# Six weight blocks turned by plain fp32 products instead of split operands

### What does this kernel compute?

```python
X = np.fft.fft(np.fft.fft(x, axis=1), axis=2).real        # x: (2, 3008, 256)
x = X.reshape(6016, 256)
gate = 1.0 / (1.0 + np.exp(-(x @ w_gate)))                # 256 x 1536
x = gate * (x @ w_val) @ w_out                            # 1536 x 256
h = x @ w_in                                              # 256 x 2048
out = (h * np.cos(h)) @ w_out2                            # 2048 x 256
```

### What was edited?

The block and the table are no longer split. Each turn multiplies the raw fp32 table by the raw fp32 block, two products of 512 columns (one for each half of the depth) for each of the two accumulators. That is 4 products a block where there were 12. The buffers `wh`, `wl` and `dhl` go, and the waits on them go to the turns' own semaphore `w_done`; the four pieces of blanking on GpSimd become two whole ones. The split of the turned result stays.

```diff
+    turns = draw[:, :].rearrange("p (h n) -> p h n", h=HALVES)
...
         def load_w(i):
             if i >= 4:
-                sp.wait_ge(w_lo, i - 3)
+                sp.wait_ge(w_done, 2 * i - 6)
...
             if i == M:
-                pool.wait_ge(w_lo, 4)
+                pool.wait_ge(w_done, 8)
                 pool.wait_ge(sums, 4)
...
-        def split_w(i):
-            act.wait_ge(w_in[i % 4], 16 * (i // 4) + 16)
-            if i >= 2:
-                act.wait_ge(w_done, 2 * i - 2)
-            nc.scalar.activation(wh[i % 2], wraw[i % 4][:, :], ACT.Copy).then_inc(w_hi, 1)
...
-        def split_w(i):
-            dve.wait_ge(w_hi, i + 1)
-            nc.vector.tensor_tensor(wl[i % 2], wraw[i % 4][:, :], wh[i % 2].bitcast(F32), ALU.subtract).then_inc(w_lo, 1)
...
         def turn(i):
-            s = i % 2
-            wh_, wl_ = (v[s].rearrange("p (h n) -> p h n", h=HALVES) for v in (wh, wl))
-            pe.wait_ge(w_lo, i + 1)
+            if i == 0:
+                pe.wait_ge(d_in, 16)
+                pe.wait_ge(w0_in, 16)
+            else:
+                pe.wait_ge(w_in[i % 4], 16 * (i // 4) + 16)
             for n in range(2):
-                cols = slice(n * P, n * P + P)
                 if i >= 2:
                     pe.wait_ge(wt_lo, 2 * i - 3 + n)
-                bank = banks[2 * s + n]
                 for h in range(HALVES):
-                    nc.tensor.matmul(bank[:, :], dh_[:, h, cols], wh_[:, h, :], start=h == 0, stop=False)
-                    nc.tensor.matmul(bank[:, :], dh_[:, h, cols], wl_[:, h, :], start=False, stop=False)
-                    last = nc.tensor.matmul(bank[:, :], dl_[:, h, cols], wh_[:, h, :], start=False, stop=h == HALVES - 1)
-                last.then_inc(w_done, 1)
+                    if i == 0 and h:
+                        pe.wait_ge(w_in[0], 16)
+                    done = nc.tensor.matmul(banks[2 * (i % 2) + n][:, :], turns[:, h, n * P:n * P + P], wraw[i % 4][:, h * WCOL:(h + 1) * WCOL],
+                                            start=h == 0, stop=h == HALVES - 1)
+                done.then_inc(w_done, 1)
                 if n == 0 and i:
                     turn_rest(i - 1)
...
-        first_turn()
+        turn(0)
```

More of the change, by code:

```diff
@@ L89, in build @@
     draw = put("draw", R + 28464, [HALVES * CW])
-    dhl = put("dhl", R + 30720, [2, HALVES, CW], F32R)
     nyq_row = put("nyq_row", R + 30720, [2, UK])
@@ L99, in build @@
     WB = R + 19392 + M * 4 * UK
-    HOLE = BK + 6
     wraw = [put("wraw0", 0, [WC]), put("wraw1", SP_, [WC]), put("wraw2", WB, [WC]), put("wraw3", WB + WC, [WC])]
-    wh = [ph[:, HOLE:HOLE + WC], qh[:, HOLE:HOLE + WC]]
-    wl = [pl[:, HOLE:HOLE + WC], ql[:, HOLE:HOLE + WC]]
     nyq = put("nyq", R, [PAIRS])
@@ L128, in build @@
     banks = [top.enter_context(nc.psum_tensor(f"bank{i}", [P, 512], F32)) for i in range(8)]
-    dh_, dl_ = dhl[:, 0, :, :], dhl[:, 1, :, :]
+    turns = draw[:, :].rearrange("p (h n) -> p h n", h=HALVES)
     PX, QX, PH, QH = banks[4:8]
@@ L156, in build @@
     odd_in, ev_in = [sem(f"odd_in{m}") for m in range(M)], [sem(f"ev_in{i}") for i in range(2 * M)]
-    w0_in, w0_hi, w0_lo = sem("w0_in"), sem("w0_hi"), sem("w0_lo")
-    zeros, blank, d_hi, d_lo, w_hi, w_lo = sem("zeros"), sem("blank"), sem("d_hi"), sem("d_lo"), sem("w_hi"), sem("w_lo")
+    w0_in = sem("w0_in")
+    zeros, blank = sem("zeros"), sem("blank")
     w_done, w_rest, wt_hi, wt_lo = (sem(n) for n in ("w_done", "w_rest", "wt_hi", "wt_lo"))
@@ L370, in _ @@
         pool.dma_start(ident[:, :], ident_in).then_inc(id_in, 16)
-        for i, (t, cols) in enumerate(((qh, slice(0, HOLE)), (ql, slice(0, HOLE)), (qh, slice(HOLE + WC, PAIRS)), (ql, slice(HOLE + WC, PAIRS)))):
-            nc.gpsimd.memset(t[96:P, cols].bitcast(F32), 0.0).then_inc(blank, 1)
+        for i, t in enumerate((qh, ql)):
+            nc.gpsimd.memset(t[96:P, :].bitcast(F32), 0.0).then_inc(blank, 1)
             pool.wait_ge(blank, 1 + i)
@@ L526, in odd_hi @@
                     act.wait_ge(f_out, 4 * b + 2 * q + i)
-                    act.wait_ge(blank, 4 + 2 * b)
+                    act.wait_ge(blank, 2)
                     nc.scalar.activation(dst[rows(q), col(b, u)], fbuf[rows(q), q, i, :], ACT.Copy).then_inc(o_hi, 1)
@@ L532, in even_hi @@
             act.wait_ge(e_done, 4 * b + n + 1)
-            act.wait_ge(w_lo, WCH)
-            act.wait_ge(blank, 4 + 2 * b)
+            act.wait_ge(w_done, 2 * WCH)
+            act.wait_ge(blank, 2)
             nc.scalar.activation((ph, qh)[q][rows(q), col(b, 1 + u)], EV[2 * u + q][rows(q), 0:FU[1 + u]], ACT.Copy).then_inc(e_hi, 1)
@@ L549, in _ @@
         nc.scalar.activation(scrap[:, 0:4], scrap[:, 4:8], ACT.Sigmoid)
[L550 to L556, removed]
         turned_hi(0)
-        split_w(2)
         turned_hi(1, (0,))
@@ L561, in _ @@
         turned_hi(1, (1,))
-        split_w(3)
         odd_x_hi(0)
@@ L567, in _ @@
         turned_hi(2, (1,))
-        split_w(4)
         turned_hi(3, (0,))
@@ L573, in _ @@
         even_x_hi(1)
-        split_w(5)
         turned_hi(4, (0,))
@@ L843, in odd_rest @@
                 dve.wait_ge(o_hi, 4 * b + 2 * q + i)
-                dve.wait_ge(w_lo, WCH)
                 nc.vector.tensor_tensor(lo[rows(q), col(b, u)], fbuf[rows(q), q, i, :], hi[rows(q), col(b, u)].bitcast(F32), ALU.subtract).then_inc(o_lo, 1)
```

### Where does the old version spend its time?

How to read it: one execution, slowest core, us unless ns; L and a number is a source line. 1 busy time by engine, 2 the same in 40 slices (tenths; PEclk the granted TensorE clock), 3 DMA queues, 4 the chain that set the end, 5 groups by cost and what they waited for, 6 DMA issues and landing times.

```text
span 950.1 us, 14421 instructions
## 1 busy us (share of the span) xinstructions
PE 942.4 (99%) x4171; PEld 777.2 (82%) x4171; DVE 747.3 (79%) x1160; ACT 597.8 (63%) x1076; POOL 648.3 (68%) x527
## 2 busy tenths in 40 slices
PE   9999999999999999999999999999999999999998
PEld 7788888888888888888888888888888888888886
DVE  7989988888888988998766767667676667667666
ACT  7565454454454554555677677677767767767765
POOL 3137788889888799799476666756656665765552
PEclk9999999999999999999999999999999999999999
DMA  9940211211210300213700200110020011001001
GB/s 373 337 100 1 66 45 45 83 43 44 83 65 22 126 33 34 114 33 114 271 1 0 87 2 1 45 44 1 1 87 1 1 44 44 1 1 45 0 1 44
DMA packets 24273, 59.02 MB, mean 62 GB/s; under 512 B 7822, under 2 KB 14618, under 8 KB 23450
## 3 DMA queue, kind: packets, MB, share of 16 engines
q1 hardware_dynamic: 22636, 51.10, 15.0%
q0 software_dynamic: 1440, 7.02, 1.9%
q10 hardware_dynamic: 144, 0.26, 0.1%
HBM read 38.14 MB, written 20.24 MB: 61 GB/s over the span
## 4 chain that ended last, share of the span: by engine, by line
PE 91%; DVE 1%; issue 0%; ACT 0%; DVEq 0%; ACTq 0%
PE bank L1293 24%; PE bank L1231 20%; PE bank L1313 9%; PE bank L1315 9%; PE bank L1314 9%; PE bank L1266 7%; PE bank L1267 7%; PE bank L1268 7%; DVE gv L1012 0%; DVE bank L1050 0%; DVE gl L1016 0%; DVE yo L1078 0%; DVE rem L1004 0%; ACT sn L710 0%; DVE val L957 0%
## 5 line engine op out<-in xcount | busy, mean ns | idle before, releaser
L443 POOL TENSOR_TENSOR gl<-gv,gh 128x502 fp32r<-128x502 f32 x189 | 241.3, 1287 | 183.9 <-ACT gh L718 183.9
L425 POOL TENSOR_TENSOR al<-act_,ah 128x502 fp32r<-128x502 f32 x144 | 189.5, 1337 | 4.7 <-ACT ah L624 4.7
L1012 DVE TENSOR_TENSOR gv<-sn,bank 128x502 f32<-128x502 f32 x192 | 129.8, 676 | 50.8 <-ACT sn L710 48.5
L1004 DVE SCALAR_TENSOR_TENSOR rem<-rnd,bank 128x502 f32<-128x502 int32 x192 | 125.5, 674 | 56.1 <-ACT rnd L703 55.8
L718 ACT ACTIVATE gh<-gv 128x502 fp32r<-128x502 f32 x192 | 118.4, 617 | 80.5 <-DVE gv L1012 80.2
L624 ACT ACTIVATE ah<-act_ 128x502 fp32r<-128x502 f32 x144 | 89.5, 625 | 107.7 <-PE bank L1268 47.0
L420 POOL TENSOR_TENSOR act_<-gate,val 128x502 f32<-128x502 f32 x72 | 112.9, 1568 | 62.1 <-DVE val L957 58.9
L710 ACT ACTIVATE sn<-rem 128x502 f32<-128x502 f32 x192 | 119.0, 620 | 52.3 <-DVE rem L1004 52.3
L1313 PE MATMUL bank<-gh,wo 128*128 128x502 f32 x384 | 150.1, 391 | 0.1
L1315 PE MATMUL bank<-gh,wo 128*128 128x502 f32 x384 | 149.7, 390 | 0.0
L1314 PE MATMUL bank<-gl,wo 128*128 128x502 f32 x384 | 149.5, 389 | 0.0
(11 more groups left out here) (161 smaller groups left out, 1742.0 us busy)
## 6 DMA issues: line engine op xcount, KB each, us to landing
xin<-xq SPq DMA_DIRECT2D x6, 1032.0 KB, 7.9
x_d<-xr SPq DMA_DIRECT2D x6, 1004.0 KB, 3.8
xr<-x_d SPq DMA_DIRECT2D x6, 1004.0 KB, 4.8
out<-yo SPq DMA_DIRECT2D x10, 502.0 KB, 2.8
tev<-tev_d POOLq DMA_DIRECT2D x6, 756.0 KB, 10.4
wo_d<-wot SPq DMA_DIRECT2D x8, 512.0 KB, 2.8
wo<-wo_d SPq DMA_DIRECT2D x8, 512.0 KB, 5.0
w_d<-w2t SPq DMA_DIRECT2D x4, 896.0 KB, 4.7
```

Source lines behind the costliest of these rows:

```text
L425: nc.gpsimd.tensor_tensor(al[:, f % 2, s, :], act_[:, s, :], ah[:, f % 2, s, :].bitcast(F32), ALU.subtract).then_inc(a_lo, 1)
L443: nc.gpsimd.tensor_tensor(gl[:, e, :], gv[:, e, :], gh[:, e, :].bitcast(F32), ALU.subtract).then_inc(g_lo, 1)
L1012: nc.vector.tensor_tensor(gv[:, e, :], sn[:, e % 2, :], bank_of(q, (C11, C12, C22, CHAIN)[e]), ALU.mult).then_inc(gvs, 1)
```

### How long did it take before?

| | |
|---|---|
| median of 3 runs | 953.2 us |
| profiled execution, span | 950.1 us |
| TensorE busy | 942.4 us (99%) |
| VectorE busy | 747.3 us (79%) |
| ScalarE busy | 597.8 us (63%) |
| GpSimd busy | 648.3 us (68%) |
| chain that ended last | TensorE 91%, VectorE 1% |

### What happened to the run time?

Change in run time: +0.16%.

The changed kernel takes 953.34 us (median of 12 runs) against 951.78 us for the kernel before on the same chip: a ratio of 1.0016, with a 95% interval of 1.0009 to 1.0024. It is slower by about 1.6 us, 0.16%, where 957.0 was forecast in a range from 953.8. The kernel before stood at 953.2 us in the three runs that the prediction had; over twelve it is 951.78. All ratios here are worked out from the fast executions (one of those first three took 2405.51 us) and are not exactly the quotients of the medians beside them.

The account below looks back on a forecast made before the run. The prediction took TensorE to bound the kernel where the change acts: 953.2 us, plus 5.6 for dearer products, less 1.7 of waits given back, made 957.1 us. It forecast 957.0 us, range 953.8 to 961.5.

Parts of the forecast that it names:

- TensorE bounds the stretch: Where the change acts: TensorE busy 942.4 of 950.1 us, holding 91% of the chain that ended last.
- ScalarE's and VectorE's lost work lies off the path: First 26 us: about 7 us on ScalarE and 8 on VectorE go, hardly any of it on the path.
- the dearer products pass to the end less what idle time gives back: Rest of the kernel: bound by TensorE, it passes the delay on; 5.6 us more work, less 1.7 given back.
- The price of a plain fp32 product: In the turns: estimated as four old passes, 0.93 us each; 0.70 would give 951.5 us, 1.2 would give 963.
- The extra work: TensorE's turns: 24 products at 0.93 us, 22.3 us, replace 72 at 0.232 us, 16.7 us: 5.6 us more.
- What is given back: TensorE's waits: 0.7 us for the low parts and about 1.0 us at 40 to 44 us.
- The two waits for low parts: First 26 us: TensorE waited for VectorE's subtractions only 0.4 and 0.3 us, 0.7 us given back.
- The sum: Whole kernel: 953.2 + 5.6 - 1.7 = 957.1 us, predicted as 957.0 us.
- The start of the sum: Whole kernel before the change: taken as 953.2 us.

### Why was the prediction wrong?

The main cause of the measured 1.6 us is TensorE's own work in the six turns. It is late by it at 33 us, and 1.0 us of that is never given back. With the products changed alone and every split still made, the kernel took 953.67 us against 951.85 for the kernel before, 0.18% slower, where the whole change is 0.16% slower: the same within the intervals.

- **That TensorE bounds the stretch and ScalarE's and VectorE's lost work lies off the path: right for this kernel.** The run with every split still made shows it. It isn't right as a rule: with the low parts left out and the products at their old price, the kernel took 953.79 us against 951.89, slower though VectorE had some 7 us less to do.
- **That the dearer products pass to the end less what idle time gives back: right in kind.** Eleven more products of zeros, 2.55 us, put into the kernel before brought it from 951.85 to 953.12 us, only half. The same eleven in the changed kernel ended at 955.51, some 2 us over it: there the waits were already used up.
- **The price of a plain fp32 product: mis-sized, the step that failed most.** The estimate was four fp32r passes at their distance of 0.232 us, 0.93 us. It measured 0.856 us, as two matmuls in the trace that start 0.428 us apart. The extra work is 24 x 0.856 - 72 x 0.232 = 3.8 us, not 5.6. This is the largest error, 1.8 us. The Trainium skill, FP8 and Floating Point Precision, TensorE Precision Notes, has true fp32 as four passes through the array. The trace agrees in the time: 0.856 us is close to four times 512 columns at the 2.4 GHz of a granted clock of 1.00, 0.853 us. An fp32r product of 512 columns adds about 0.02 us to its columns, which the plain one does not pay four times.
- **What is given back: mis-sized, 2.7 us and not 1.7.** The two waits for low parts were counted as 0.3 and 0.4 us, from the column of idle time. By the starts they cost 0.43 and 0.53: 8.51 to 9.17 us and 12.29 to 13.05, less 0.23 for the product itself. In each case the next product then started 0.33 us later and not 0.23 (9.17 to 9.50, 13.05 to 13.39), another 0.2 in all. Modelled ends of matmuls reach beyond the next start, so that column shows too little. At 37 to 45 us the way from the fourth odd tile to the fifth took 44.45 - 36.80 = 7.65 us before and 45.49 - 39.35 = 6.14 after, 1.5 us and not 1.0.
- **The sum.** 3.8 - 2.7 is 1.1 us, where 5.6 - 1.7 was 3.9. The two profiled executions differ by 1.0 us; the first product started at 5.97 us in one and at 5.83 in the other, and that 0.14 is chance, since it started anywhere from 5.65 to 6.33 us in the traces of plain fp32 turns. The medians differ by 1.6 us. The profiled execution of the changed kernel, at 952.9 us, lies 0.4 under its median, and what makes the others longer isn't located. The start of the sum was off as well: 953.2 us was the median of three runs, one of them of 2405.51 us, and 951.78 that of twelve.

Why freed VectorE time brought nothing is only partly settled. Up to 42 us the DMA queues are full in each of these kernels (405 to 430 GB/s at 40 to 42 us). With the low parts left out, VectorE's earlier folds let the fifth input tile be asked for at 27.0 us and no longer at 29.95, and the slowest of the first three tables took 16.0 us to land where it took 12.3 before; in the changed kernel it was 28.2 us and 13.8. Without the low parts TensorE then waited 3.0 us for tables, and its granted clock fell to 0.50 for a while. With that load put back to 30.6 us the slowest of the three landed in 11.9 us and the wait for the tables was gone, but 2.5 us of waiting and the lower clock came back behind it through the late tile: 953.82 us. With the second three tables asked for at 33.5 us instead of 29.4 the wait for the first three stayed at 2.6 us and the time was 953.94. The changed kernel has TensorE 2.56 us later when the tables are due, and no such wait; that this lateness hides the same fault is argued from the landings, and no run shows it by itself. The Trainium skill, DMA: Bandwidth & Descriptors, Issuing engines are not separate DMA queues, says that transfers share the same 16 DMA engines whichever engine asks. The traces agree: the load that moved from 27.0 to 30.6 us is asked for by SyncE, and the tables that then landed in 11.9 us instead of 16.0 are asked for by GpSimd.

### What carries over to other kernels?

Price a delay on the bottleneck engine by the distance of the starts of its instructions, and then look for the waits ahead of it that are set by something else: those give it back once, up to their size, and no further delay finds them again. Work taken off a second engine can have an effect though it is off the path: it also sets when that engine's buffers come free, and so the order of the transfers. Where the queues are full, a better place for one load can be a worse one for another. Where three fp32r passes with their splits stand against one plain fp32 product, compare 0.70 us with 0.86 for 512 columns, and pay the difference only to be rid of splits that the bottleneck engine waits for.

### What did the hardware show that was not expected?

- A plain fp32 product of 128x512 shows as two matmuls with a weight load each, 0.428 us apart, 0.856 us in all; three fp32r passes take 0.70 and four would take 0.93.
- With the low parts left out, TensorE waited 0.83 and 2.22 us and had 0.38 us of work at 36 to 38 us. Behind that the granted clock read 0.50 at 40 to 42 us, and products of 376 columns stood 0.31 us apart instead of 0.17. The fourth odd tile took 3.16 us from its first product to the one behind it (40.40 to 43.56), where it took 2.05 in the changed kernel (39.35 to 41.40): 1.1 us more. With the fifth input tile asked for later, a single wait of 2.52 us was followed by 0.50 at 44 to 46 us. The 1.0 us of waits at 39 to 44 us in the kernel before cost no clock. So a long wait here costs more than its length.
